# Other orders on ScalarE and VectorE in the feed-forward part of an attention, soft mixture and Mish kernel

## The diff under test

In the first block, from unit 2 on, ScalarE does the inverse of the unit before ahead of the rounding of w_out, and from unit 3 on ahead of the new unit's exponential as well. VectorE takes, at unit 1, the cap first, then the activation of unit 0, and only then that unit's low part of w_out. In the later blocks, and in the steps that drain the first, ScalarE's exponential goes behind the rounding, the inverse and the bank copies, and VectorE's cap and products go behind the bank copies and the activation of the unit before. No work is added or taken away.

```diff
             def ff_step(j, u):                      # ScalarE
                 if first(j) and 1 <= u < NUN:
-                    if u >= 2:
-                        cut_high(0, u - 2)
-                    exponent(0, u)
-                    if u >= HI_BY_POOL:
-                        cut_w_out_high(u)
                     if u == 1:
+                        exponent(0, 1)
                         copy_parts(2)
                         copy_parts(3)
-                    invert(0, u - 1)
-                    if u == 1:
+                        invert(0, 0)
                         copy_high(2)
                         copy_high(3)
+                        return
+                    cut_high(0, u - 2)
+                    if u == 2:
+                        exponent(0, 2)
+                    invert(0, u - 1)
+                    if u > 2:
+                        exponent(0, u)
+                    cut_w_out_high(u)
                     return
-                at = lagged(j, u, 0, NUN)
-                if at:
-                    exponent(*at)
+                if first(j):
+                    exponent(0, 0)
+                    return
                 at = lagged(j, u, 2, NUN)
                 if at:
                     cut_high(*at)
...
                         sc.copy(stage_rows(t, o), out_psum[o]).then_inc(out_by_act, 1)
+                at = lagged(j, u, 0, NUN)
+                if at:
+                    exponent(*at)
...
                     if u == 0:                      # VectorE
                         pack_m(0)
                         pack_m(1)
-                    else:
+                    if u > 1:
                         cut_w_out(u - 1)
                         activated(0, u - 1)
                     cap(0, u)
                     if u == 1:
+                        activated(0, 0)
+                        cut_w_out(0)
                         pack_m(2)
                         pack_m(3)
                     products(0, u)
                     if u == NUN - 1:
                         cut_w_out(u)
                     return
-                at = lagged(j, u, 0, NUN)
-                if at:
-                    cap(*at)
-                    products(*at)
...
                 at = lagged(j, u, 1, NUN)
                 if at:
                     activated(*at)
+                at = lagged(j, u, 0, NUN)
+                if at:
+                    cap(*at)
+                    products(*at)
```

## The program it belongs to

```python
def _moe2_ref(x, w_in, w_out):       # x: 1536 x 512, w_in: 512 x 2048, w_out: 2048 x 512
    h = x @ w_in
    sp = np.where(h > 20.0, h, np.log1p(np.exp(np.minimum(h, 20.0))))
    g = h * np.tanh(sp)
    return (g @ w_out).astype(np.float32)

def reference(**kwargs):
    ...
    x = _moe_ref(x=x, **moe_kwargs)
    return _moe2_ref(x=x, **moe2_kwargs)
```

## Where the time went without the edit

| what | value |
|---|---|
| time, median of 3 (lowest to highest) | 481.09 us (481.02 to 482.62) |
| profiled execution | 480.76 us, its span 478.5 us, granted clock 0.993 |
| busy, share of the span | PE 93%, DVE 62%, ACT 65%, POOL 25% |
| feed-forward, one unit each (mean) | fe 1.03 us, fr 1.15 + 1.06 us, g_hi 1.05 us on ACT; fu 1.29, fv 1.22, g 1.70 us on DVE; g_lo 3.00 us on POOL |
| first matmul of the layer's outputs | 323.44 us |

### One profiled run, no edit

How to read it: one execution, slowest core, us unless ns; L and a number is a source line. 1 busy time by engine, 2 the same in 40 slices (tenths; PEclk the granted TensorE clock), 3 DMA queues, 4 the chain that set the end, 5 groups by cost and what they waited for, 6 DMA issues and landing times.

```text
span 478.5 us, 7317 instructions
## 1 busy us (share of the span) xinstructions
PE 444.4 (93%) x2631; PEld 303.8 (63%) x2631; DVE 298.6 (62%) x510; ACT 309.2 (65%) x468; POOL 119.5 (25%) x85
## 2 busy tenths in 40 slices
PE   4579999999999999999999799879998799999997
PEld 3456667676766767666666323327766688878885
DVE  5254655656555565556663531169999998889851
ACT  3368788787887777877783111076776776677660
POOL 2050402104031040400000000014344455555551
PEclk9999999999999999999999999997999999999999
DMA  9798864789756896777628599990000020002002
GB/s 196 156 191 184 192 132 105 148 267 282 156 126 143 275 281 137 250 145 260 237 83 339 200 380 391 385 387 29 1 0 0 3 86 1 0 4 83 0 1 88
DMA packets 50944, 75.67 MB, mean 158 GB/s; under 512 B 24832, under 2 KB 27776, under 8 KB 50816
## 3 DMA queue, kind: packets, MB, share of 16 engines
q1 hardware_dynamic: 50408, 73.85, 53.7%
q10 hardware_dynamic: 504, 1.39, 1.3%
HBM read 51.45 MB, written 3.15 MB: 114 GB/s over the span
## 4 chain that ended last, share of the span: by engine, by line
PE 74%; DVE 8%; ACT 7%; DMA 6%; issue 4%; ACTq 1%; DVEq 0%; SPq 0%
PE unit L351 29%; PE o_acc L351 25%; PE unit L1080 14%; DMA w<-in_moe_w 4%; DVE g L966 2%; PE o_acc L1046 2%; ACT fr L724 2%; DVE nmax L806 1%; ACT fr L726 1%; PE unit L1152 1%; ACT fe L710 1%; PE o_acc L1108 1%; ACT wo_hi L731 1%; DMA turned<-in_q 1%; DVE fu L955 1%
## 5 line engine op out<-in xcount | busy, mean ns | idle before, releaser
L806 DVE TENSOR_REDUCE nmax<-unit 128x1 f32<-128x768 f32 x96 | 91.8, 956 | 89.4 <-PE unit L351 88.6
L623 ACT ACTIVATE probs<-unit,shift,keep 128x768 f32<-128x768 f32 x96 | 95.6, 996 | 52.7 <-DVE shift L809 52.7
L351 PE MATMUL unit<-op 128*128 128x512 f32 (+1 forms) x384 | 93.3, 366 | 4.0 <-DMA op<-bit 4.0
L588 POOL TENSOR_TENSOR g_lo<-g,g_hi 128x1024 fp32r<-128x1024 f32 x24 | 71.9, 2996 | 76.4 <-ACT g_hi L717 76.4
L1080 PEld LDWEIGHTS unit<-ident,probs 128*128 128x128 f32 x576 | 63.7, 142 | 38.8 <-ACT probs L623 23.4
L1080 PE MATMUL unit<-ident,probs 128*128 128x128 f32 x576 | 82.8, 280 | 5.0 <-ACT probs L623 4.7
L632 ACT COPY turned<-unit 128x768 f32<-128x768 f32 x96 | 76.6, 798 | 0.7 <-PE unit L1080 0.7
L351 PE MATMUL o_acc<-turned,vn 128*64 128x384 f32 x384 | 71.9, 498 | 0.0
L351 PEld LDWEIGHTS unit<-op 128*128 128x128 f32 x384 | 59.6, 193 | 13.7 <-issue 8.8
L539 POOL TENSOR_SCALAR cuts<-qk_t 128x768 fp32r<-128x768 f32 x14 | 11.7, 839 | 138.4 <-ACT qk_t L615 107.0
L351 PE MATMUL unit<-wo_hi,g_hi 128*128 128x512 f32 x96 | 39.1, 408 | 7.1 <-ACT g_hi L717 5.2
(11 more groups left out here) (143 smaller groups left out, 545.6 us busy)
## 6 DMA issues: line engine op xcount, KB each, us to landing
w<-in_moe_w SPq DMA_DIRECT2D x16, 2048.0 KB, 11.3
op<-cuts SPq DMA_DIRECT2D x31, 384.0 KB
op<-cuts SPq DMA_DIRECT2D x31, 192.0 KB
w_in_sb<-in_moe_w_in SPq DMA_DIRECT2D x4, 1024.0 KB, 14.3
wo_raw<-in_moe_w_out SPq DMA_DIRECT2D x4, 1024.0 KB, 14.5
vn<-in_v SPq DMA_DIRECT2D x8, 384.0 KB, 3.3
out_x<-stage SPq DMA_DIRECT2D x12, 256.0 KB, 2.2
qn<-in_q SPq DMA_DIRECT2D x14, 192.0 KB, 4.4
```

The lines of the kernel that those rows point to most:

```text
L351: return nc.tensor.matmul(out_, lhsT, rhs, start=start, stop=stop, skip_group_check=True)
L588: gp.tensor_tensor(g_lo[n % 2][:, :], g[n % 2][:, :], g_hi[n % 2][:, :].bitcast(F32), ALU.subtract).then_inc(g_lo_done, 1)
L623: sc.activation(probs[i % 3][:, :], unit("S", i)[:, 0:S], ACT.Exp, bias=shift[:, g % 4, t:t + 1], scale=keep[:, g % 4, t:t + 1], accum_out ...
L806: ve.tensor_reduce(nm, unit("S", i)[:, 0:S], AX.X, ALU.max, negate=True).then_inc(max_done, 1)
```

## Expected

The prediction took TensorE to bound the later blocks and a ring through VectorE, ScalarE and GpSimd to set the first block's unit. Gains of 1.2 + 0.9 + 1.2 = 3.3 us gave 477.9 us, range 476.6 to 480.2.

## On the chip

The kernel now needs 0.73% less time.

| what | before | changed |
|---|---|---|
| time, median (lowest to highest), 7 runs each | 481.02 us (478.94 to 482.62) | 477.42 us (476.92 to 478.68) |
| ratio, 95% interval | | 0.9927 (0.9906 to 0.9948) |
| span of the profiled execution | 478.5 us | 475.3 us |

The kernel is 3.5 us faster (2.5 to 4.5 by the interval). The waits of TensorE in the feed-forward part, 318 us to the end (total us, times, longest us), answer to the earlier trace rows. In all, 9.5 us have become 7.3; the wait for the bank copies has all but gone.

A forecast was written before the change was run, and what follows sets the result against it.

The forecast's parts named there:

- The end of the first block: End of the first block: activation of unit 7 put first wins 0.9 us, bank copy not behind an inverse 1.2.
- The start of the first block: Start of the first block: activation 0 ahead of its w_out work wins 0.4 us, unit 2's earlier inverse 0.8.
- The ring: First block: activation, ScalarE rounding, GpSimd low part, VectorE low part of w_out make a 6.41 us unit, expected no shorter.
- The way to the other side: Later blocks: cap waits for activation, activation for inverse; at 6.4 us a unit, 486 us. Slower by over 0.5%: 0.06.
- the sum: Gains at the first block's start and end: 1.2 + 0.9 + 1.2 = 3.3 us; later blocks keep TensorE full.

## Review

### Why the prediction was right, and which of its terms were not what they seemed

**The cause of the gain.** The change makes the second block's outputs start about 3 us earlier (in the traces the bank copy ahead of them comes 2.93 us earlier, from a common starting point), through two parts of near the same size: new orders in the first block, and VectorE's activation ahead of the next unit's cap and products from the end of the first block on. With the first block's new orders alone the kernel took 479.48 us, ratio 0.9963 (0.9947 to 0.9979); with VectorE's new order in the later blocks alone 479.47 us, ratio 0.9966 (0.9952 to 0.9980); with everything 477.42 us, ratio 0.9927 (0.9906 to 0.9948). 1.8 and 1.6 us add up to 3.4 (3.2 with the 1.4 us that both engines' later orders gave), where 3.5 were measured and 3.3 forecast (477.9 us). The intervals of the parts are 0.7 to 0.8 us to each side.

**The end of the first block was sized right.** The forecast had TensorE win 0.9 us because the activation of unit 7 no longer stands behind the next block's cap and products, and 1.2 us because the bank copy no longer stands behind an inverse (its text says "about 1 us", its sum 1.2). In the traces that activation is 4.9 us earlier from a common starting point, the wait of 0.87 us is gone, and the wait for the bank copy went from 1.64 to 0.32 us: 2.2 us against 2.1. TensorE's timeline, two rows before and one of the changed kernel:

```profile
374.12 0.50 PE L351 MATMUL unit<-wo_hi,g_hi 128*128 128x512 f32 x1 [0.87 <-ACT g_hi L717]
381.97 0.50 PE L351 MATMUL unit<-wo_hi,g_hi 128*128 128x512 f32 x1 [1.64 <-ACT stage L770]
...
378.79 0.50 PE L351 MATMUL unit<-wo_hi,g_hi 128*128 128x512 f32 x1 [0.32 <-ACT stage L773]
```

That the 0.87 us are gone is not proof by itself, since TensorE was slow ahead of that place in the changed kernel. With the later orders alone its clock was 1.00 over 360 to 382 us, and the wait was gone too, the bank copy's again 0.32 us. It is VectorE's order that does it. ScalarE's exponential behind the inverse adds nothing: with both engines changed in the later blocks the bank copy is within 0.02 us of where VectorE's change alone puts it.

**The start of the first block was right in size and wrong in one reason.** Of the 1.2 us forecast, 0.4 were VectorE's order at unit 1; the traces have 0.53. The other 0.8 were the inverse of unit 2, no longer behind an exponential and a rounding. The traces have 0.87: from the activation of unit 0 to that of unit 2 it is 15.46 us before and 14.59 changed. But it is not a fixed cost of the old order. It was there because TensorE ran the outputs of unit 0 at a granted clock of 0.50 for 5.3 us, which made the hidden matmuls and with them the exponential of unit 3 late. In two traces with the old order in which that stretch began at the full clock, activation 2 followed activation 0 by 14.63 and 14.64 us; in another one with the old order at 0.50 it took 15.34. With the new order it is 14.57 and 14.60 us even where the outputs of unit 0 begin with 6.0 and 5.3 us at 0.50. So the new order takes TensorE's clock out of the chain. In how many executions of the old kernel it was in it, the times can't say: with ScalarE's order in the first block alone the ratio was 0.9981 (0.9962 to 1.0000). The forecast took the 0.8 us from one execution that had them, and that they came out is in part luck.

**The ring was read right.** The forecast said that a unit of the first block takes 6.4 us as a ring: activation, rounding, low part on GpSimd, w_out's low part on VectorE, and that the change leaves it so. It went from 6.41 to 6.36 us, which gave 0.24 us that were not forecast. With GpSimd's operation cut to half its columns in five units, w_out's low part took 1.22 us instead of 2.18 and a unit 5.47. VectorE looked full before, and 1 us of each unit of that was waiting inside an operation. GpSimd's 2.97 us hold a wait too, by what these rows suggest: with ScalarE's later order alone, where VectorE stood idle beside it, the same operation took 2.41 us (the first row below), and in the changed kernel's ring it begins while VectorE's product u is still at work, for 0.70 us more (the other two).

```profile
403.05 2.41 POOL L588 TENSOR_TENSOR g_lo<-g,g_hi 128x1024 fp32r<-128x1024 f32 x1 [6.12 <-ACT g_hi L717]
...
336.73 1.23 DVE L961 SCALAR_TENSOR_TENSOR fu<-fe 128x1024 f32<-128x1024 f32 x1
...
337.26 2.96 POOL L588 TENSOR_TENSOR g_lo<-g,g_hi 128x1024 fp32r<-128x1024 f32 x1 [3.38 <-ACT g_hi L717]
```

The Trainium skill, page "SBUF — State Buffer", section "Who interferes with whom", states a rule for this: a VectorE instruction with two inputs in SBUF and a GpSimd instruction that reads SBUF exclude each other, and the second one stands until the first is done. The traces agree: where w_out's low part met GpSimd's operation it ended 1.1 us behind it, while the product with h, whose second input is in PSUM, took 1.22 us in every unit, GpSimd at work or not.

**The way to the other side did not come, and was a real one.** The forecast feared that cap behind the activation would stretch a unit of the later blocks to 6.4 us. With the full change VectorE's unit is 5.46 us there (activations at 384.84 and 390.30 us), under TensorE's 5.9, and TensorE is busy for 10.00 of 10 us. The collisions that I feared went away instead: the activation now starts after GpSimd is done (GpSimd ends at 384.73 us, the activation starts at 384.84), and its mean fell from 1.70 to 1.22 us. The chain that makes a loss lay next to it. With ScalarE's later order alone, VectorE's left as it was, a unit took 8.52 us and the kernel 525.58 in a single run.

**What was not in the sum: the clock takes some of it back.** In the changed kernel's trace TensorE waited 2.0 us ahead of the second block's first hidden matmuls and then ran at a granted clock of 0.63 over 358.4 to 363 us, in a stretch in which it had no other wait. All three traces in which ScalarE has its new first-block order and TensorE waits at this place (2.0 to 2.3 us) have such a fall (0.83 over 358 to 368 us), and none of the four with the old order has it (1.00), though TensorE waits 2.3 us there too; whether the order brings the fall was not tried. ScalarE's row for the bank copy shows what that cost:

```profile
378.15 1.07 ACT L773 COPY stage<-unit 128x512 f32 x2 [0.61 <-PE o_acc L351]
```

ScalarE had finished the inverse and stood 0.61 us until TensorE's outputs were done. At the full clock, I infer, the copy could have started that much earlier. This fits the sum of the parts: 0.53 + 0.87 + 0.24 in the first block and 1.99 at its end are 3.63 us, and the trace has 2.93 (the 1.99 are 60.26 less 57.44 us from activation 0 to the bank copy with the later orders alone, less the 0.83 us of its faster start). That the whole missing 0.7 us is the clock's is inferred from these rows and was not tried by itself. It also explains why the traces of the full change and of the later orders alone reach the bank copy within 0.09 us: the one lost 0.7 us to the clock, the other was spared 0.83. So what the first block adds to the later order rests on the measured times. And 3.3 us forecast against 3.5 measured is no closer a hit than the interval of 2.5 to 4.5 us allows: in this trace 0.24 us came that were not forecast, and some 0.7 us went back.

### What to carry to other kernels

When two engines pass tiles back and forth, their orders are one decision: the same move on ScalarE was worth nothing with VectorE's and cost 44 us without it (a single run). Write down the ring of one unit for each pair of orders and compare it with the engine that should be the bound. At a change from one block to the next, look for the new block's work standing ahead of the old block's last result, since there the bound engine has no other work. And before an idle stretch is booked as a gain, ask whether it is a cost of the order or of one execution's clock.

### What the runs showed of the hardware

- An engine can be shown as busy all the time while nearly 1 us of each 6.4 us is waiting. VectorE's operation on w_out, with both inputs in SBUF, took 2.18 us beside GpSimd and 1.22 alone, with nothing shown as idle. In the changed kernel even the cap, with one input, took 1.30 us where it ran beside GpSimd at 319.07 us, and 0.69 elsewhere.
- TensorE's granted clock fell to 0.50 after different waits. Before: after a wait of 3.17 us, for 5.3 us, and not after 2.31 us. In the changed kernel: not after 2.74 us, but after 1.99 us, and again after 2.04 us. With the new orders in the first block alone: after 2.73 us, for 6.0 us. With GpSimd's operation halved: not after 2.74 and 0.92 us. With ScalarE's first block order alone it fell at 312 to 316 us, where TensorE had just waited 0.7 and 0.4 us between small matmuls, as it did in the other traces without a fall. The Trainium skill, page "TensorE: Matmul & The Clock Gate", section "HAM oscillation — how this bites in real kernels", puts such falls down to idle gaps of TensorE. The traces agree that waits come ahead of each fall, but the length of the last wait alone does not sort them here.
